# First loads in another order, and a causal mask from a triangle made on the chip

**Trace summary.** The page is one execution under the profiler, slowest core; times in us unless marked ns, Lnnn a source line. Parts: engine busy times, 40 slices in busy tenths (PEclk is TensorE's granted clock), DMA queues, the critical chain, the costliest instruction groups (busy, mean ns, idle before and its releaser), DMA issues.

```text
span 384.2 us, 6030 instructions
## 1 busy us (share of the span) xinstructions
PE 369.8 (96%) x2490; PEld 343.6 (89%) x2490; DVE 186.9 (49%) x267; ACT 132.1 (34%) x213; POOL 112.7 (29%) x82
## 2 busy tenths in 40 slices
PE   6799899998999999999999999999999999999996
PEld 4577677777899999999999998899899999999996
DVE  3846866747579324211264642550461229167514
ACT  3266456557564211111222412437136211212100
POOL 4634885451589510000015330019115000000000
PEclk9899999999999999999999999999999999999999
DMA  8934544550044310000002230004100000000314
GB/s 287 389 117 164 155 123 135 183 201 6 23 142 138 112 55 2 0 2 0 2 0 86 66 124 2 0 0 138 55 2 0 0 2 0 3 1 2 123 43 164
DMA packets 15292, 29.21 MB, mean 76 GB/s; under 512 B 1824, under 2 KB 4000, under 8 KB 15264
## 3 DMA queue, kind: packets, MB, share of 16 engines
q1 hardware_dynamic: 14544, 27.92, 22.0%
q10 hardware_dynamic: 720, 0.89, 0.7%
HBM read 25.67 MB, written 3.15 MB: 75 GB/s over the span
## 4 chain that ended last, share of the span: by engine, by line
PE 86%; issue 4%; POOL 4%; DVE 3%; ACT 1%; DMA 1%; ACTq 0%; POOLq 0%; DVEq 0%
PE bank L442 53%; PE ypair L442 18%; PE bank L416 8%; PE ypair L390 2%; PE bank L349 2%; DVE wtheta_lo L668 1%; PE bank L403 1%; DMA table<-in_tables 1%; PE ypair L380 1%; PE bank L364 1%; POOL ks L821 1%; POOL zr L828 1%; POOL wtok L834 1%; POOL qs L809 1%; DVE xl L678 1%
## 5 line engine op out<-in xcount | busy, mean ns | idle before, releaser
L442 PE MATMUL bank<-wtok,ring 128*128 128x384 f32 x432 | 79.5, 335 | 0.6 <-DVE frac L718 0.5
L442 PEld LDWEIGHTS bank<-wtok,ring 128*128 128x128 f32 x432 | 75.0, 188 | 1.7 <-DVE frac L718 0.8
L442 PE MATMUL bank<-wsg_hi,ring 128*128 128x384 f32 x144 | 38.3, 334 | 0.0
L834 POOL TENSOR_TENSOR win_lo<-stage,win_hi 128x512 fp32r<-128x512 f32 x8 | 13.2, 1660 | 74.6 <-ACT win_hi L605 74.6
L705 DVE TENSOR_TENSOR ring<-x,ring 128x768 fp32r<-128x768 f32 x16 | 18.4, 1154 | 31.3 <-ACT ring L589 31.3
L589 ACT ACTIVATE ring<-x 128x768 fp32r<-128x768 f32 x16 | 13.5, 846 | 46.3 <-PE bank L442 46.3
L834 POOL TENSOR_TENSOR wtok<-stage,wtok 128x768 fp32r<-128x768 f32 x12 | 25.6, 2161 | 10.2 <-ACT wtok L605 10.2
L442 PE MATMUL ypair<-wtok,ring 128*128 128x384 f32 x144 | 28.5, 334 | 0.0
L705 DVE TENSOR_TENSOR ring<-zi,ring 128x512 fp32r<-128x512 f32 x12 | 16.2, 1369 | 22.7 <-ACT ring L589 22.7
L442 PEld LDWEIGHTS bank<-wsg_hi,ring 128*128 128x128 f32 x144 | 26.2, 188 | 0.0
L442 PEld LDWEIGHTS ypair<-wtok,ring 128*128 128x128 f32 x144 | 25.3, 188 | 0.1
(11 more groups left out here) (108 smaller groups left out, 755.0 us busy)
## 6 DMA issues: line engine op xcount, KB each, us to landing
q_in<-in_qT SPq DMA_DIRECT2D x12, 256.0 KB, 3.5
kT_in<-in_kT SPq DMA_DIRECT2D x12, 256.0 KB, 4.2
outT<-x SPq DMA_DIRECT2D x16, 192.0 KB, 1.8
k_in<-in_k SPq DMA_DIRECT2D x11, 256.0 KB, 4.5
v_in<-in_v SPq DMA_DIRECT2D x11, 256.0 KB, 2.7
stage<-in_w_tok_rT SPq DMA_DIRECT2D x6, 384.0 KB, 5.2
stage<-in_w_tok_iT SPq DMA_DIRECT2D x6, 384.0 KB, 3.0
stage<-in_w_sgT SPq DMA_DIRECT2D x6, 384.0 KB, 2.9
```

Source lines behind the costliest of these rows:

```text
L442: mm = pe.matmul(banks[n][:, 0:cols], still[a], move[w], start=(k == 0 and j == 0), stop=(k == p.k - 1 and j == 2))
L834: pool.tensor_tensor(lo, stage[:, (n + DT) % STAGE, 0:src.shape[1]], hi, ALU.subtract).then_inc(w_ready, 1)
```

**Starting point.**

- time, median of 3 runs: 388.15 us (387.07 to 388.25)
- time of the profiled execution: 385.92 us
- its span in the trace: 384.2 us
- TensorE matmul busy: 369.8 us (96%)
- VectorE busy: 186.9 us (49%)
- ScalarE busy: 132.1 us (34%)
- GpSimd busy: 112.7 us (29%)
- chain that ended last: TensorE 86%, issue 4%, GpSimd 4%, VectorE 3%, DMA 1%, ScalarE 1%

**Reference program.**

```python
gamma = 1.0 - 2.0 ** (-5.0 - np.arange(H))
for t in range(S):                       # attention, per head
    state = gamma * state + k[t] v[t]^T
    y[t] = q[t] @ state / sqrt(head_dim)
x = y, heads side by side                # (2, 768, 512)

theta = x @ w_theta                      # first mixing layer
u = x + w_tok_r @ (x * cos(theta)) + w_tok_i @ (x * sin(theta))
x = u + maximum(u @ w_ch, 0)

h = gelu_tanh(x @ w_in)                  # second mixing layer
a, g = halves of h;  g = layernorm(g) * g_ln
out = x + (a * (w_sg @ g + b_sg)) @ w_out
```

**Modification.** The table of decays goes first on ScalarE's queue, ahead of the decays of q. The first v moves from ScalarE's queue to SyncE's, between the first kT and `w_theta`. GpSimd makes a 128x128 triangle of zeros and ones before anything else, which needs no load. VectorE makes each half of `cmask` in one multiplication of that triangle with the decays, both broadcast; the two `affine_select` over `cmask` and the four copies are gone. The host puts the decays in the order of the two halves.

```diff
+        causal = a2.take("causal", [P, P])
@@ sync: first loads
             load_scores(0)
+            sp.dma_start(v_in[:, 0, :], v[0, 0]).then_inc(v_arrived[0], 16)
             for n in range(DT):
                 load_weight(n)
@@ scalar: first loads
+            act.dma_start(table[:, :], tables).then_inc(tables_in, 16)
             act.dma_start(qdec[:, :, :], q_decay).then_inc(qdec_in, 16)
-            act.dma_start(table[:, :], tables).then_inc(tables_in, 16)
             act.dma_start(k_in[:, 0, :], k[0, 0]).then_inc(k_arrived[0], 16)
-            act.dma_start(v_in[:, 0, :], v[0, 0]).then_inc(v_arrived[0], 16)
             act.dma_start(ident[:, :], identity).then_inc(ident_in, 16)
@@ vector
+            dve.wait_ge(causal_ready, 1)
             dve.wait_ge(tables_in, 16)
             for r in range(2):
-                for j in range(2):
-                    decay = mdec[:, 4 * j + 2 * r:4 * j + 2 * r + 2]
-                    dve.tensor_copy(cmask[:, r, 2 * j:2 * j + 2, :], decay.unsqueeze(2).broadcast_to([P, 2, P])).then_inc(cmask_filled, 1)
+                decay = mdec[:, r * PAIRS:(r + 1) * PAIRS].unsqueeze(2).broadcast_to([P, PAIRS, P])
+                dve.tensor_tensor(cmask[:, r, :, :], causal[:, :].unsqueeze(1).broadcast_to([P, PAIRS, P]), decay,
+                                  ALU.mult).then_inc(cmask_ready, 1)
@@ gpsimd
+            pool.memset(causal[:, :], 1.0).then_inc(causal_filled, 1)
+            pool.wait_ge(causal_filled, 1)
+            pool.affine_select(out=causal[:, :], in_=causal[:, :], compare_op=ALU.is_ge, fill=0.0, base=0,
+                               pattern=[[1, P]], channel_multiplier=-1).then_inc(causal_ready, 1)
...
             scale_q(0)
-            for r in range(2):
-                pool.wait_ge(cmask_filled, 2 * r + 2)
-                pool.affine_select(out=cmask[:, r, :, :], in_=cmask[:, r, :, :], compare_op=ALU.is_ge, fill=0.0, base=0,
-                                   pattern=[[0, PAIRS], [1, P]], channel_multiplier=-1).then_inc(cmask_ready, 1)
             scale_k(0)
```

More of the change, by code:

```diff
@@ L141, in build @@
         tables_in = sem("tables_in")
-        cmask_filled = sem("cmask_filled")
+        causal_filled = sem("causal_filled")
+        causal_ready = sem("causal_ready")
         cmask_ready = sem("cmask_ready")
@@ L892 @@
     q_decay = pair_gamma[:, :, None] ** (t + 1) / np.sqrt(HD)
-    m_decay = gamma[None, :] ** -(t[:, None] + 1.0)
+    by_half = gamma.reshape(2, 2, 2).transpose(1, 0, 2).reshape(H)
+    m_decay = by_half[None, :] ** -(t[:, None] + 1.0)
     k_decay = [gamma[None, :] ** -(P * c + t[:, None] + 1.0) for c in range(C)]
```

**Estimate beforehand.** TensorE was taken to bound the kernel nearly everywhere, except where it starves in the first 17 us. Low parts starting 0.95 us earlier and about 0.35 us saved in them sum to about 1.3 us, giving 386.9 us, range 385.9 to 388.2 us.

**After the run.** New time over old: 0.9926, so faster.

The kernel after took 384.69 us (median of six, 383.9 to 385.83), the kernel before 387.69 us (median of six, 387.0 to 388.28): ratio 0.9926, 95% interval 0.9902 to 0.995. The two profiled executions are much closer: 385.15 us with a span of 383.4 us after, 385.92 us with a span of 384.2 us before. So the traces account for 0.8 us of the 3.0 us, and the experiments ask where the rest was.

The account below looks back on a forecast made before the run.

Parts of the forecast that it names:

- 1.3 us, read from one trace: Start-up, up to the first theta: estimated sum of the savings, about 1.3 us, which can't pass 1.85 us.
- The mask was put near 7 us: Start-up: without GpSimd's two selections between decays and mask, the mask should be ready near 7 us.
- it was put near 7.8 us: First masking on VectorE: waits for the first scores, starts near 7.8 us instead of 8.04.
- the low parts of `w_theta` were put at 9.5 us: VectorE's four `wtheta_lo`: start near 9.5 us, 0.95 us earlier, as the first k no longer holds up the state.
- the decays of q were put 0.4 us later: Loads at the start: q's decays, landed at 4.82 us before, now go out second, perhaps 0.4 us later.
- the end follows the first theta: From chunk 0's theta, TensorE fills the loop at 7.11 us a chunk; an earlier first theta moves the end equally.
- the low parts were to save 0.35 us: First of four `wtheta_lo`, 1.37 us each beside GpSimd: now runs mostly alone, saving about 0.35 us more.

**Why the prediction was wrong.**

The forecast was 386.9 us, 1.3 us under the 388.15 us that the kernel before had then shown; measured were 384.69 us against 387.69 us.

**Main cause of the measured 3.0 us: which executions were drawn, not the shorter start-up.** Both kernels scatter over 384 to 388 us, and the twelve executions of the first comparison drew the upper part of the one and the lower part of the other. All six of the kernel before stood at 387.0 to 388.3 us; of 89 later executions, on four later occasions, each on a chip of its own, 50 stood below 386.6 us, around 385.4. The same kernel after, timed again twice, gave ratios of 1.0 (0.9982 to 1.0018) and 0.997 (0.9953 to 0.9988) instead of 0.9926.

**Behind most of the scatter of the kernel before stand stretches in which TensorE runs at half speed.** The mean granted clock of each of the 89 executions is on record. Of 23 at 1.00 (no stretch recorded) none took over 386.6 us, of 51 at 0.996 (what a trace with one such stretch reads) 25 did, of 15 below that 14 did. With TensorE's idle time in the first 17 us filled by matmuls that nothing reads, the kernel before took 385.45 to 385.80 us in ten of ten executions. What a high time can hold was seen in a trace at 387.99 us of the kernel before with one matmul on zeros at the start in place of five: TensorE idled 2.97 us ahead of the first theta, the granted clock then fell to 0.50 inside it, and theta took 4.34 us instead of 3.00.

Not shown: the clock of the first six executions of the kernel before is not on record, and no trace caught the unaltered kernel before at a high time, or the kernel after at 384 us. One kernel does not fit: the kernel after, with idle time filled at two places, fell into two groups, five executions at 384.1 to 385.2 us and five at 386.7 to 387.3, with the granted clock at 1.00 in all ten. That reading leaves room for half speed from the start, which a trace of the kernel after at 386.45 us shows under a reading of 1.00; whether this made the upper five is open.

**What lasts of the change** is, by the two repeats, 0 and 0.3%: one execution in 24 above 386.6 us against 19 in 39 of the kernel before beside it. Which part of the change does this is open: with the new order of loads alone two of ten executions stood above 386.6 us (both at 386.65), with the new mask alone four of ten, beside 10 of 31 of the kernel before, too few to tell the parts apart. What the shorter start-up is worth at full clock is open too. The kernel after with six warm matmuls and fillers at four places took 385.58 us, the filled kernel before 385.59; but there the fillers themselves held up the state and the low parts of `w_theta` by about 0.3 us.

**The step that failed: 1.3 us, read from one trace, was taken off a base of 388.15 us that was not that trace's time and did not last.** The profiled execution stood at 385.92 us, and the 2.2 us between the two had no term: TensorE's speed was taken as given, although that trace shows the granted clock at 0.50 from 9.2 to 12.7 us. In its place the runs showed a base that moves by more than the change is worth: the kernel before had medians of 387.69, 385.54, 385.5, 386.84 and 386.81 us on five occasions, and the kernel after, timed beside it on three of them, was faster by 3.0 us (first), not at all (third, ratio 1.0) and by 1.3 us (fifth, ratio 0.997). A change of the start-up moves both the idle time ahead of a half-speed stretch and what lies under it.

**The schedule was read rightly for the profiled execution.** The mask was put near 7 us and was ready at 5.35, which gained nothing, as the masking waits for the scores: it was put near 7.8 us and came at 7.96; the low parts of `w_theta` were put at 9.5 us and came at 9.49; the decays of q were put 0.4 us later and came 0.54 us later. It was partly luck: in two later traces of the same code the low parts began at 10.97 and 10.59 us, later than in the kernel before, since the first k landed late in both (its scaling began at 8.36 and 7.98 us instead of 7.29) and delta ran at half speed. That the end follows the first theta held in every trace in which that theta ran at full speed: span less the start of theta in the chain is 384.2 - 17.50 = 366.7 us before, 383.4 - 16.64 = 366.8 after, 384.7 - 18.02 = 366.7 in a repeat of the kernel after at 386.45 us.

**Two sizes were off.** First, the low parts were to save 0.35 us by running beside less work of GpSimd. They saved 5.49 - 4.40 = 1.09 us in the first trace of the kernel after, and nothing in the two later ones (5.50 and 5.49 us). It is a step, not a share, and the mean of four, 1.37 us, hid it: one low part alone takes 0.68 us, as the first of them already did before the change, and one that meets GpSimd 1.52 to 1.78. When the first of them began 0.70 us or more ahead of GpSimd's scaling of the second q, two ran alone and the four took 4.40 us, in four traces; with 0.57 us or less, 5.5 us, in six; and where GpSimd was first, 6.23 us. The landing of a load decides it. The Trainium skill ("SBUF — State Buffer", "SBUF: two separate sides") has these two engines sharing a port pair by an exclusive lock that whoever starts first holds for its whole instruction; the steps agree with that.

Second, the estimated 1.3 us became 0.86 us at the first theta. In that trace the half-speed stretch now lay on delta (the matmuls that add a chunk to the running state), transposes and carried outputs of chunk 1: 16.57 - 13.40 = 3.2 us, where the kernel before, at full speed, had needed 15.65 - 13.77 = 1.9 us. The low part of x was ready at 14.42 + 1.16 = 15.58 us, so theta waited about 1 us for this alone. And the chain had moved: it now waited for the second q, loaded behind 1 MB of `w_theta` and the first v with the DMA moving about 390 GB/s until 18 us, and q was there no earlier than before (10.54 against 10.55 us). In one later trace the chain went through the first k and the low parts again.

**What to carry to other kernels.**

Where the times of one kernel fall into groups further apart than the change is worth, explain the groups before sizing the change: set the profiled execution's own time beside the median, and time both kernels again on other chips before believing a gain below 1%. Set each execution's granted clock beside its time: here that alone sorts most of the high times. Here a start-up with idle TensorE time was a lottery over the clock. Fillers took the spread away in the kernel before (from 3.4 us to 0.35 us), but filling at two places left it in the kernel after, and fillers that stand in the chain change the schedule that is to be compared, so look for them there. Shortening a chain pays until the next load is the last to arrive, so look for that load first.

**What was not expected of the hardware.**

- The same code shows the half-speed stretch at other places in each trace: 13.4 to 16.8 us, from the start to about 17.5 us, and 9.1 to 12.4 us in three traces of the kernel after. The Trainium skill ("TensorE: Matmul & The Clock Gate", "What's actually happening") states of the rise at the start of a kernel that its point varies from run to run. These traces agree: the first scores took 1.16 us in two of the three, at full speed, and 2.08 us in the other. For the fall, the trace of the kernel before at 387.99 us shows what its place can cost: 4.34 us for the first theta instead of 3.00 and 1.23 us for the outputs after it instead of 1.02, 1.55 us in all.
- The granted clock of the profile can read 1.00 where the instructions show half speed: in a repeat of the kernel after, at 386.45 us, it read 1.00 from 6 to 18 us, while scores took 2.08 us against 1.16 in other traces. The duration of a known matmul is the safer witness. TensorE in stretches, that repeat:

```profile
6.00:9.00 3.00, 2.08 (x16) 1.00 1.02 368
12.00:18.00 6.00, 5.28 (x56) 1.00 1.02 351
```

- Why all six first executions of the kernel before were high while 39 of 89 later ones were is open: at that share six in a row would come about 7 times in 1000, and at the highest share of one chip, 11 of 17, about 7 times in 100, so the chip or the occasion may have a part in it. Why three of the kernel after came as low as 383.9 to 384.2 us (spans of 382.2 to 382.5 us) is known in part: their mean granted clock is 1.00, 0.999 and 1.00, against 0.996 in the profiled execution at 385.15 us. Nor are such times the change's alone, as eight executions of the kernel before at a clock of 1.00 took 384.30 to 384.66 us. By 366.7 us from theta to the end, such a span puts the first theta at about 15.5 to 15.8 us, which would be the start-up with no half-speed work ahead of it; that is an estimate, and no trace caught it.
